# Gated attention and two feed-forward layers on one core: V's pooling sums move to VectorE, and the first tile's attention is laid out anew

## The chip, the cores and the metric

One core of one Trainium2 chip runs the whole program. The metric is the device time of one execution in microseconds (us); the median of several executions is compared.

## The reference

Inputs are q, k and v, 4 batches x 8 heads x 576 tokens x 64, and the weights of two feed-forward layers (512 to 2048 to 512).

```python
q_d, k_d, v_d = (a.reshape(B, H, 144, 4, D).mean(axis=3) for a in (q, k, v))
out_d = softmax(q_d @ k_d.T / 8) @ v_d            # pooled attention, repeated 4 times along the tokens
out_local = softmax(mask(q @ k.T / 8)) @ v        # only |i - j| < 4
x = (repeat(out_d, 4) + out_local)                # to 2304 x 512
h = x @ w_in;  x = (h * sigmoid(h)) @ w_out       # layer 1
h = x @ w_in2; out = elu(h) @ w_out2              # layer 2
```

## The kernel before, in words

**Tiles.** Layer 1 handles the 2304 tokens in eight tiles of 288 (half a batch), layer 2 in six of 384. Each float32 factor is split into a high and a low float16 part and three products are taken, so each output of `pe_hidden` (L836) and `pe_out1` (L891) needs three matmuls for each of its chunks. A tile's half of 16 hidden outputs is followed by a half of 4 output columns with 16 chunks each.

**Attention is woven in.** Attention for the tokens of tile t + 1 runs inside tile t. A pair of heads of a batch is a pair; a unit is two pairs; each tile does two units (base = 2t + 2) in ten steps: per unit two pooled steps (72 queries) and three local steps (two blocks of 96 queries with 102 keys each). A step is: scores on TensorE (L251), statistics on VectorE (`dve_stats`, L341), exponential on ScalarE (L364), reciprocal of the sums on VectorE (`dve_recip`, L389), normalisation of the probabilities on GpSimd (`pool_norm`, L401, in place, 72x288 or 96x408 elements), transpose on TensorE (`pe_turn`, L278), eviction on ScalarE (`act_turned`, L410), values on TensorE (L296), and on VectorE `dve_values` (L420), which writes the tokens into x_all. Buffers alternate by step.

**Places.** The order is written out by hand. A tile has 32 places, 0 to 15 behind each hidden output and 16 to 31 behind each quarter of an output column (12 matmuls). A `Plan` (L506) gives for each of the ten steps the place of each part: STEADY (L518) for tiles 1 to 6, OPENING (L519) for tile 0. Every engine walks the same places in its own queue: `pe_attention` (turn, values, scores in this order), `dve_attention` (pool, recip, stats, take), `act_attention` (evict, exp). Each hidden output also costs VectorE a gate (`dve_gate1`, L870, which frees the PSUM bank: TensorE's output f + 2 waits for it) and a low half (`dve_low`, L883), and ScalarE a tanh and a high half. The attention of the very first tile's tokens runs ahead of tile 0, in slots (L473 to L503).

**Pooling.** `dve_pool` (L324) sums q and, for the first half of a batch (hf = 0, odd tiles), also k over four tokens. V's rows are summed on GpSimd by `pool_v` (L446), three adds of 72x256 elements for each pair: before step 0 of an odd tile for the first unit's two pairs and before step 2 for the second's. Outside the slots they share one raw buffer, v_raw, so on SyncE each `load_rows` (L990) waits until the pair before it has been summed. SyncE's loads (L1034 to L1070) stand in one queue: what is behind a waiting load waits too.

**Weights.** Tile 0 also prepares w_out1: maxima by ScalarE or VectorE (L660, L626), the scale (L638, L644), then for each of eight chunks a high half on ScalarE (`act_weight_hi`, L667) and a low half on VectorE (`dve_weight_lo`, L674, 1024 elements, called a split here), at the places of L693 to L696. Output column d of tile 0 waits for chunks 2d and 2d + 1. w_in2 and w_out2 are looked at in tiles 1 and 2 and split from tile 3 on.

**Turn of tiles.** When the next tile's tokens are there, VectorE takes their maximum (`dve_tokens_max`, L788, 1152 elements; in tile 0 four parts, L777), TensorE spreads it over the partitions, and `dve_split` (L793) and `act_split` make the next tile's operand, while TensorE works through its last output column.

## Time and profile before

| | |
|---|---|
| median of 3 runs | 910.07 us (908.88 to 913.23) |
| the profiled execution | 909.59 us |
| its span in the trace | 907.8 us |
| TensorE, VectorE, ScalarE, GpSimd busy | 873.0, 504.5, 469.0, 104.2 us |
| granted clock of TensorE over the span | 0.998 of 2.4 GHz |

The profile is one execution. Busy time is the time in which an engine executes; what is left is waiting, and each wait is put down to the instruction that released it. The times in the trace count from the start of the span. The slots run until 38 us; tile 0 begins at 41.65, tiles 1 to 7 at 117.6, 179.8, 239.2, 301.7, 361.8, 423.3 and 482.4 us, and layer 2 at 529.7.

### The profile page before, as it was taken

To read this page: it belongs to the slowest core of one execution; us is meant where nothing else is said; L and a number is where in the kernel's file an instruction comes from. 1 tells how busy PE (TensorE), PEld (TensorE's weight loads), DVE (VectorE), ACT (ScalarE), POOL (GpSimd) and SP (SyncE) were. 2 spreads that over 40 slices of the span, in tenths; PEclk is the share of its full clock that TensorE was granted. 3 is DMA by queue.
4 is the path that set the end of the run, shared out by engine and by line. 5 is a ranking of instruction groups with operands and counts; after the bars stand their busy time and mean duration, and the time that the engine had idled before them with its cause. 6 is when DMAs were issued, how large, how long until landed. Compare 5 with 4: busy or idle time off the path is not lost.

```text
span 907.8 us, 17669 instructions
## 1 busy us (share of the span) xinstructions
PE 873.0 (96%) x6621; PEld 585.7 (65%) x6621; DVE 504.5 (56%) x1215; ACT 469.0 (52%) x1299; POOL 104.2 (11%) x139
## 2 busy tenths in 40 slices
PE   6888799999999999999999999999999999999998
PEld 4566577877778777777788865455464554554553
DVE  5887677384585774854734747155174173371540
ACT  4787557567565564653744655164173261451540
POOL 5202323013041023320210000000000000000000
PEclk9999999999999999999999999999999999999999
DMA  9803321614302224010000400000000000000000
GB/s 262 299 24 100 98 96 31 212 52 123 120 28 76 60 69 126 27 29 15 1 2 1 186 1 1 24 13 1 35 0 12 23 0 22 13 0 23 13 1 35
DMA packets 26534, 51.09 MB, mean 56 GB/s; under 512 B 1952, under 2 KB 9312, under 8 KB 26464
## 3 DMA queue, kind: packets, MB, share of 16 engines
q1 hardware_dynamic: 26464, 50.16, 17.4%
q8 instruction: 44, 0.72, 0.3%
q14 instruction: 26, 0.21, 0.1%
HBM read 45.43 MB, written 4.72 MB: 55 GB/s over the span
## 4 chain that ended last, share of the span: by engine, by line
PE 84%; DVE 8%; ACT 4%; issue 2%; POOL 1%; DMA 0%; SPq 0%; DVEq 0%; ACTq 0%; POOLq 0%
PE psum L850 36%; PE psum L953 21%; PE psum L901 19%; PE psum L319 2%; PE psum L272 2%; PE psum L292 2%; DVE g_words L887 1%; PE psum L265 1%; ACT prob L384 1%; DVE region L676 1%; PE psum L311 1%; POOL prob L406 1%; DVE g_words L334 1%; DVE gs L877 1%; DVE stat L397 1%
## 5 line engine op out<-in xcount | busy, mean ns | idle before, releaser
L850 PE MATMUL psum<-xs_words,region 128*128 128x288 f16 (+1 forms) x2688 | 388.7, 303 | 10.7 <-DVE gs L877 9.7
L850 PEld LDWEIGHTS psum<-xs_words,region 128*128 128x128 f16 x2688 | 258.1, 98 | 130.9 <-DVE gs L877 12.4
L901 PE MATMUL psum<-g_words,region 128*128 128x288 f16 x1536 | 202.4, 287 | 1.4 <-DVE region L676 1.4
L953 PE MATMUL psum<-region,g_words 128*128 128x512 f16 x864 | 188.3, 379 | 0.0
L901 PEld LDWEIGHTS psum<-g_words,region 128*128 128x128 f16 x1536 | 147.7, 98 | 39.7 <-DVE region L676 1.6
L953 PEld LDWEIGHTS psum<-region,g_words 128*128 128x128 f16 x864 | 84.6, 98 | 100.1
L934 DVE TENSOR_SCALAR region<-region 128x384 f32<-128x384 f32 x96 | 34.5, 360 | 136.9 <-ACT region L925 136.9
L406 POOL TENSOR_TENSOR prob<-prob,stat 96x408 f32<-96x408 f32 (+1 forms) x80 | 65.6, 820 | 327.5 <-DVE stat L399 327.5
L925 ACT ACTIVATE region<-psum,x_scl 128x384 f32<-128x384 f32 x96 | 55.8, 581 | 62.1 <-PE psum L850 62.1
L384 ACT ACTIVATE prob<-g_words,stat 96x102 f32<-96x102 f32 x192 | 70.1, 371 | 5.8 <-DVE stat L361 5.8
L962 ACT ACTIVATE region<-psum,x_scl 128x512 f32<-128x512 f32 x18 | 12.3, 682 | 111.0 <-PE psum L953 111.0
L887 DVE SCALAR_TENSOR_TENSOR g_words<-gs,g_words 128x288 f16<-128x288 f32 x128 | 67.6, 528 | 1.2 <-ACT g_words L867 1.2
L417 ACT ACTIVATE prob_t<-psum 102x384 f32<-102x384 f32 (+1 forms) x80 | 36.1, 452 | 59.5 <-PE psum L292 32.7
L940 DVE SCALAR_TENSOR_TENSOR region<-region,x_scl 128x384 f32<-128x384 f32 x96 | 59.4, 618 | 11.3 <-DVE region L934 0.2
L860 ACT ACTIVATE xs_words<-psum,x_scl 128x288 f32<-128x288 f32 x64 | 31.9, 499 | 57.6 <-PE psum L850 57.4
L827 ACT ACTIVATE xs_words<-x_all,x_scl 128x288 f16<-128x288 f32 (+5 forms) x30 | 22.5, 799 | 70.0 <-DVE x_scl L806 70.0
L867 ACT ACTIVATE g_words<-gs 128x288 f16<-128x288 f32 x128 | 55.6, 435 | 1.5 <-DVE gs L877 1.5
L887 DVE SCALAR_TENSOR_TENSOR g_words<-region,g_words 128x384 f16<-128x384 f32 x96 | 53.0, 552 | 0.0
L867 ACT ACTIVATE g_words<-region 128x384 f16<-128x384 f32 x96 | 50.2, 523 | 2.2 <-DVE region L940 2.2
L877 DVE SCALAR_TENSOR_TENSOR gs<-act,psum 128x288 f32<-128x288 f32 x64 | 29.1, 454 | 38.9 <-ACT act L860 38.3
L926 ACT ACTIVATE region<-psum 128x384 f32<-128x384 f32 x96 | 46.3, 483 | 0.0
L860 ACT ACTIVATE act<-psum,x_scl 128x288 f32<-128x288 f32 x64 | 31.7, 496 | 21.2 <-PE psum L850 20.7
(83 smaller groups left out, 738.3 us busy)
## 6 DMA issues: line engine op xcount, KB each, us to landing
x_all<-in_w_out SPq DMA_DIRECT2D x16, 512.0 KB, 8.1
x_all<-in_w_in SPq DMA_DIRECT2D x16, 512.0 KB, 5.8
region<-in_w_out SPq DMA_DIRECT2D x10, 512.0 KB, 7.6
region<-in_v_win SPq DMA_DIRECT2D x16, 306.0 KB
region<-in_k_t SPq DMA_DIRECT2D x8, 582.0 KB, 4.4
region<-in_q_t SPq DMA_DIRECT2D x16, 288.0 KB, 3.5
out<-region SPq DMA_DIRECT2D x18, 256.0 KB, 2.0
region<-in_w_in SPq DMA_DIRECT2D x8, 512.0 KB, 16.7
```

The costliest lines, as they stand in the source:

```text
L384: last = act.activation(prob[0:QB, s % 2, KW * n:KW * n + KW], s_sb[0:QB, s % 2, n, :], ACT.Exp, bias=stat[0:QB, s % 2, 0, n:n + 1], accum ...
L406: pool.tensor_tensor(own, own, stat[0:rows, s % 2, 3, 0:n].unsqueeze(2).broadcast_to([rows, n, w]), ALU.mult).then_inc(normed, 1)
L850: mm = pe.matmul(dst, w[:, a, f // FG, c, P * (f % FG):P * (f % FG) + P], xs[:, b, c, :], start=(c == 0 and (a, b) == (0, 0)), stop=(c == ...
L860: act.activation(act1[f % 2], psum[:, h_bank1[f % 2], 0:TILE1], ACT.Tanh, scale=x_col(HINV)).then_inc(acted, 1)
L867: act.activation(g[:, 0, f, :], gs[:, f % 2, :], ACT.Copy, scale=HSHIFT / 2 if layer == 0 else 1.0).then_inc(g_hi, 1)
L877: dve.scalar_tensor_tensor(out=gs1[:, f % 2, :], in0=act1[f % 2], scalar=1.0, in1=psum[:, h_bank1[f % 2], 0:TILE1], op0=ALU.add, op1=ALU.m ...
L887: dve.scalar_tensor_tensor(out=g[:, 1, f, :], in0=gs[:, f % 2, :], scalar=HSHIFT / 2 if layer == 0 else 1.0, in1=g[:, 0, f, :], op0=ALU.mu ...
L901: mm = pe.matmul(dst, w_out1_parts[:, a, d, f, :], g1[:, b, f, :], start=(f == 0 and (a, b) == (0, 0)), stop=(f == FC - 1 and (a, b) == PA ...
L925: act.activation(act2[:, f % 2, :], src, ACT.Exp, scale=x_col(HINV)).then_inc(acted, 1)
L926: act.activation(rel2[:, f % 2, :], src, ACT.Relu, scale=HSHIFT).then_inc(acted, 1)
L940: dve.scalar_tensor_tensor(out=gs2[:, f % 2, :], in0=own, scalar=x_col(GSCL), in1=rel2[:, f % 2, :], op0=ALU.mult, op1=ALU.add).then_inc(h ...
L953: mm = pe.matmul(dst, g2[:, b, f, P * o:P * o + P], w_out2_parts[:, a, f, :], start=(f == 0 and (a, b) == (0, 0)), stop=(f == FC - 1 and ( ...
```

## The change

GpSimd's `pool_norm` becomes `normalise`, which takes its engine; in tile 0 VectorE calls it right behind each reciprocal. For all units outside the slots V's sums are taken by VectorE (`dve_v`, two adds of 512 and 256 elements) at the places of V_AHEAD (in the tile before, for the tile after) and V_OWN; SyncE's loads stand in another order. The second pool of a steady tile moves from place 4 to 8, the places of OPENING and of w_out1's preparation are set anew, and in tiles 1 to 6 the tokens' maximum is taken in two halves, the first ahead of place 26.

```diff
--- before.py
+++ after.py
@@ -165,6 +165,7 @@
         mask_steps = sem("mask_steps")
         pooled = sem("pooled")
         v_halved = sem("v_halved")
+        v_added = sem("v_added")
         v_pooled = sem("v_pooled")
         scored = sem("scored")
         masked = sem("masked")
@@ -187,6 +188,7 @@
         w_hi = sem("w_hi")
         w_lo = sem("w_lo")
         x_parts = sem("x_parts")
+        x_halves = sem("x_halves")
         x_max = sem("x_max")
         x_spread = sem("x_spread")
         x_all_max = sem("x_all_max")
@@ -398,12 +400,12 @@
             dve.wait_ge(recip_steps, step + 1)
             dve.reciprocal(inv, total).then_inc(recipd, 1)
 
-        def pool_norm(pool, base, s, first):
+        def normalise(engine, base, s, first):
             u, par, i = unit_of(base, s)
             rows, n, w = (SPH, 2, SP) if i < DSTEPS else (QB, 4, KW)
-            pool.wait_ge(recipd, STEPS * u + i + 1)
+            engine.wait_ge(recipd, STEPS * u + i + 1)
             own = prob[0:rows, s % 2, 0:n * w].rearrange("p (n w) -> p n w", n=n)
-            pool.tensor_tensor(own, own,
+            engine.tensor_tensor(own, own,
                                stat[0:rows, s % 2, 3, 0:n].unsqueeze(2).broadcast_to([rows, n, w]),
                                ALU.mult).then_inc(normed, 1)
 
@@ -443,19 +445,27 @@
                 last = dve.tensor_tensor(dst, own, low.unsqueeze(2).broadcast_to([P, n * n4, FACTOR]), ALU.add)
             last.then_inc(o_used, 1)
 
-        def pool_v(pool, base, r, j, first):
-
-            u, par = base + r, r % 2
-            pair = pair_of(u, par, j)
-            raw = v_raw_first[2 * r + j] if first else v_raw
-            rows = [raw[0:SPH, :, f, :] for f in range(FACTOR)]
-            pool.wait_ge(vraw_in[2 * par + j], 32 * (u >> 2) + 32)
+        def pool_v(pool, r, j):
+
+            pair = 2 * r + j
+            rows = [v_raw_first[pair][0:SPH, :, f, :] for f in range(FACTOR)]
+            pool.wait_ge(vraw_in[pair], 32)
             pool.tensor_tensor(rows[0], rows[0], rows[1], ALU.add).then_inc(v_halved, 1)
             pool.tensor_tensor(rows[2], rows[2], rows[3], ALU.add).then_inc(v_halved, 1)
             pool.wait_ge(v_halved, 2 * pair + 2)
-            if not first:
-                pool.wait_ge(valued, STEPS * (u - 2) + DSTEPS)
-            pool.tensor_tensor(v_pool[0:SPH, par, j], rows[0], rows[2], ALU.add).then_inc(v_pooled, 1)
+            pool.tensor_tensor(v_pool[0:SPH, r, j], rows[0], rows[2], ALU.add).then_inc(v_pooled, 1)
+
+        def dve_v(dve, base, r, j):
+
+            u = base + r
+            dve.wait_ge(vraw_in[2 * r + j], 32 * (u >> 2) + 32)
+            dve.wait_ge(valued, STEPS * (u - 2) + DSTEPS)
+            n = 4 * (u >> 2) + 2 * r + j - PAIRS + 1
+            dve.tensor_tensor(v_raw[0:SPH, :, 0:2, :], v_raw[0:SPH, :, 0:2, :], v_raw[0:SPH, :, 2:4, :],
+                              ALU.add).then_inc(v_added, 1)
+            dve.wait_ge(v_added, n)
+            dve.tensor_tensor(v_pool[0:SPH, r, j], v_raw[0:SPH, :, 0, :], v_raw[0:SPH, :, 1, :],
+                              ALU.add).then_inc(v_pooled, 1)
 
         def pe_keep_warm(pe, n):
 
@@ -498,9 +508,9 @@
 
         def slot_pool(pool, k):
             if 0 <= k - 1 < SEG:
-                pool_norm(pool, 0, k - 1, True)
+                normalise(pool, 0, k - 1, True)
             if k in V_SLOT:
-                pool_v(pool, 0, V_SLOT.index(k) // 2, V_SLOT.index(k) % 2, True)
+                pool_v(pool, V_SLOT.index(k) // 2, V_SLOT.index(k) % 2)
 
 
         Plan = namedtuple("Plan", "scores turn values stats recip take pool exp evict")
@@ -515,11 +525,11 @@
             return Plan(scores, turn, values, scores, [e + 1 for e in exp], by_pair(bursts[2:], (1, 1)), pool, exp, turn)
 
         STEADY_BURSTS = [2, 6, 10, 14, 18, 22, 26]
-        STEADY = planned(STEADY_BURSTS, (1, 2), [0, 4], by_pair(STEADY_BURSTS, (1, 2)))
-        OPENING = Plan(scores=by_pair([12, 15, 18, 21, 24]), turn=[15, 16, 18, 19, 21, 22, 23, 24, 26, 27],
-                       values=by_pair([17, 21, 22, 25, 27]), stats=by_pair([12, 15, 18, 21, 24]),
-                       recip=[14, 15, 17, 18, 20, 21, 23, 24, 26, 27], take=by_pair([18, 21, 23, 25, 28]), pool=[9, 13],
-                       exp=[13, 14, 16, 17, 19, 20, 22, 22, 25, 26], evict=[15, 16, 18, 20, 21, 22, 23, 25, 26, 27])
+        STEADY = planned(STEADY_BURSTS, (1, 2), [0, 8], by_pair(STEADY_BURSTS, (1, 2)))
+        OPENING = Plan(scores=by_pair([12, 15, 16, 21, 22]), turn=[15, 16, 18, 19, 21, 22, 23, 24, 26, 27],
+                       values=by_pair([16, 21, 22, 24, 27]), stats=[12, 12, 15, 15, 18, 19, 21, 21, 24, 24],
+                       recip=[14, 15, 17, 18, 20, 21, 23, 24, 26, 27], take=[18, 19, 21, 21, 23, 23, 24, 24, 28, 28], pool=[10, 13],
+                       exp=[13, 14, 17, 17, 19, 20, 22, 22, 25, 25], evict=[15, 16, 18, 19, 21, 22, 23, 25, 26, 28])
 
         def plan_of(t):
             return OPENING if t == 0 else STEADY
@@ -536,12 +546,28 @@
             for s in steps_at(plan.scores, place):
                 pe_scores(pe, base, s, False, hf)
 
+        V_AHEAD, V_OWN = {0: [28], 2: [17, 22], 4: [17, 22]}, {1: [1, 5, 12], 3: [4, 12], 5: [4, 12]}
+
+        def dve_v_at(dve, t, place):
+            if place in V_AHEAD.get(t, []):
+                n = V_AHEAD[t].index(place)
+                dve_v(dve, 2 * t + 4, n // 2, n % 2)
+            if place in V_OWN.get(t, []):
+                n = len(V_AHEAD[t - 1]) + V_OWN[t].index(place)
+                dve_v(dve, 2 * t + 2, n // 2, n % 2)
+
         def dve_attention(dve, t, hf, place):
             base, plan = 2 * t + 2, plan_of(t)
+            dve_v_at(dve, t, place)
             for r in steps_at(plan.pool, place):
                 dve_pool(dve, base, r, False, hf)
+            if t < NT1 - 2:
+                for r in steps_at(STEADY.pool, place - 2 * FC):
+                    dve_pool(dve, base + 2, r, False, 1 - hf)
             for s in steps_at(plan.recip, place):
                 dve_recip(dve, base, s, False)
+                if t == 0:
+                    normalise(dve, base, s, False)
             for s in steps_at(plan.stats, place):
                 dve_stats(dve, base, s, False, hf)
             for s in steps_at(plan.take, place):
@@ -690,10 +716,10 @@
             pe.wait_ge(w_lo, lo_count(i, c))
 
 
-        HI0_AT, LO0_AT = [None] * 4 + [1, 2, 5, 9], [None] * 2 + [1, 2, 5, 7, 8, 10]
-        SEEN1_AT = [None, 0, 2, 3, 16, 17, 15, 19]
-        TOP1_AT, SPREAD1_AT, SCALE1_AT = [6, 20], [7, 20], [7, 20]
-        HI1_AT, LO1_AT = [11, 12, 15, 18, 20, 21, 23, 25], [14, 16, 18, 20, 22, 23, 26, 27]
+        HI0_AT, LO0_AT = [None] * 4 + [1, 4, 5, 9], [None] * 2 + [1, 3, 5, 7, 8, 10]
+        SEEN1_AT = [None] + [0, 2, 3, 16, 17, 15, 18]
+        TOP1_AT, SPREAD1_AT, SCALE1_AT = [4, 19], [6, 20], [9, 20]
+        HI1_AT, LO1_AT = [10, 14, 15, 18, 20, 21, 24, 25], [13, 15, 18, 19, 22, 23, 26, 27]
         SEEN_AT, TOP_AT, SPREAD_AT = [16, 17, 18, 20, 22, 24, 26, 28], 30, 2
         SPLIT2_AT = [16, 20, 24, 28]
 
@@ -784,6 +810,16 @@
             dve.wait_ge(x_parts, len(TOKEN_PARTS) * (t + 1))
             dve.tensor_reduce(x_col(XMAX), x_scl[:, XPART:XPART + len(TOKEN_PARTS)], AX.X,
                               ALU.max).then_inc(x_max, 1)
+
+        def dve_half_max(dve, t, half):
+
+            dve.wait_ge(o_used, SEG * t + STEPS * (half + 1))
+            dve.tensor_reduce(x_col(XPART + half), x_all[:, 2 * half:2 * half + 2, TILE1 * t:TILE1 * t + TILE1], AX.XY,
+                              ALU.max, apply_absolute_value=True).then_inc(x_halves, 1)
+
+        def dve_halves_max(dve, t):
+            dve.wait_ge(x_halves, 2 * t - 2)
+            dve.tensor_reduce(x_col(XMAX), x_scl[:, XPART:XPART + 2], AX.X, ALU.max).then_inc(x_max, 1)
 
         def dve_tokens_max(dve, layer, t):
             T = TILE1 if layer == 0 else TILE2
@@ -1048,15 +1084,12 @@
                         else:
                             sp.wait_ge(w_lo, lo_count(2, c - 2))
                         load_split(2, c)
-                if t % 2 == 1:
-                    load_rows(u - 2, 0, 1)
-                    load_windows(u - 1, 1, 0)
-                    load_rows(u - 1, 1, 0)
-                    load_rows(u - 1, 1, 1)
                 load_qk(u, 0, hf, False)
                 if hf == 0:
                     load_rows(u, 0, 0)
                 load_windows(u, 0, hf)
+                if hf == 0:
+                    load_rows(u, 0, 1)
                 if t in (1, 2):
                     for c in range(SLOTS2, WCH):
                         wait_seen(sp, t + 1, c - SLOTS2)
@@ -1066,8 +1099,11 @@
                         sp.wait_ge(w_lo, lo_count(2, c - 2))
                         load_split(2, c)
                 load_qk(u + 1, 1, hf, False)
-                if hf:
-                    load_windows(u + 1, 1, hf)
+                if hf == 0:
+                    load_rows(u + 1, 1, 0)
+                load_windows(u + 1, 1, hf)
+                if hf == 0:
+                    load_rows(u + 1, 1, 1)
             sp.wait_ge(h_ready, H1)
             for c in range(WCH):
                 load_split(3, c)
@@ -1172,9 +1208,11 @@
                         dve_part_max(dve, 1, part)
                     dve_parts_max(dve, 1)
                 else:
-                    places(0, FC)
-                    dve.wait_ge(o_used, STEPS * (2 * t + 4))
-                    dve_tokens_max(dve, 0, t + 1)
+                    places(0, 10)
+                    dve_half_max(dve, t + 1, 0)
+                    places(10, FC)
+                    dve_half_max(dve, t + 1, 1)
+                    dve_halves_max(dve, t + 1)
                 dve_split(dve, 0, t + 1, t + 1)
 
             for t in range(NT1 - 1):
@@ -1288,13 +1326,10 @@
             for k in range(SLOTS):
                 slot_pool(pool, k)
 
-            for t in range(NT1 - 1):
+            for t in range(1, NT1 - 1):
                 base = 2 * t + 2
                 for s in range(SEG):
-                    if s % 2 == 0 and s < PAIRS and t % 2 == 1:
-                        for j in range(2):
-                            pool_v(pool, base, s // 2, j, False)
-                    pool_norm(pool, base, s, False)
+                    normalise(pool, base, s, False)
 
 
 # ---- launch: one core; the host only lays the inputs out ----
```

## Rows read from the trace of the kernel before

**Rows 1.** The page: busy us of each engine, share of the span, instructions.
```profile
PE 873.0 (96%) x6621; PEld 585.7 (65%) x6621; DVE 504.5 (56%) x1215; ACT 469.0 (52%) x1299; POOL 104.2 (11%) x139
```

**Rows 2.** Busy us by stretch: both halves of tile 0, then tiles 2 and 3.
```profile
core 0: us, PE busy (x) PEld busy (x) DVE busy (x) ACT busy (x) POOL busy (x), PEclk, DMA share, GB/s
41.65:71.22 29.57, 25.97 (x202) 18.52 (x202) 24.14 (x51) 25.71 (x55) 0.00 (x0) 1.00 0.12 44
71.22:117.60 46.38, 37.60 (x373) 28.90 (x373) 30.79 (x82) 26.95 (x86) 12.80 (x13) 0.96 0.40 127
...
179.80:239.20 59.40, 59.39 (x573) 46.98 (x572) 34.34 (x102) 39.52 (x128) 10.49 (x14) 1.00 0.37 116
239.20:301.70 62.50, 60.09 (x575) 47.01 (x573) 43.36 (x107) 35.78 (x116) 13.94 (x19) 1.00 0.23 65
```

**Rows 3.** The same for the first halves of tiles 3 and 2.
```profile
239.20:272.50 33.30, 31.09 (x297) 23.92 (x295) 27.44 (x67) 20.48 (x71) 10.68 (x15) 1.00 0.10 30
179.80:210.50 30.70, 30.69 (x296) 23.89 (x295) 23.01 (x65) 20.05 (x71) 4.58 (x6) 1.00 0.19 64
```

**Rows 4.** Waits of TensorE in tile 3, then in tile 4: us, times, longest.
```profile
PE psum L850 <- DVE gs L877: 2.1, 3, 1.0
PE psum L683 <- DVE x_scl L790: 0.2, 1, 0.2
...
PE psum L683 <- DVE x_scl L790: 0.7, 1, 0.7
```

**Rows 5.** Timeline of tile 3: VectorE (start, duration), then GpSimd.
```profile
249.91 1.34 DVE L334 TENSOR_REDUCE g_words<-region 128x288 f32<-128x1152 f32 x1
...
257.39 0.45 DVE L887 SCALAR_TENSOR_TENSOR g_words<-gs,g_words 128x288 f16<-128x288 f32 x1
...
259.86 1.00 DVE L887 SCALAR_TENSOR_TENSOR g_words<-gs,g_words 128x288 f16<-128x288 f32 x1
260.79 1.51 DVE L397 TENSOR_SCALAR stat<-stat 96x4 f32<-96x4 f32 x1
...
260.62 0.82 POOL L458 TENSOR_TENSOR region<-region 72x256 f32<-72x256 f32 x1
261.41 0.86 POOL L406 TENSOR_TENSOR prob<-prob,stat 96x408 f32<-96x408 f32 x1
```

**Rows 6.** Waits of TensorE in tile 0's second half.
```profile
PE psum L292 <- POOL prob L406: 4.6, 3, 2.9
PE psum L289 <- POOL prob L406: 2.0, 1, 2.0
PE psum L901 <- DVE region L676: 1.4, 1, 1.4
PE psum L319 <- DVE x_all L443: 0.7, 1, 0.7
```

**Rows 7.** Timeline near tile 0's end: VectorE, GpSimd.
```profile
107.88 1.25 DVE L676 SCALAR_TENSOR_TENSOR region<-x_all,w_scl,region 128x1024 f16<-128x1024 f32 x1
...
108.04 1.82 POOL L406 TENSOR_TENSOR prob<-prob,stat 96x408 f32<-96x408 f32 x1 [3.05 <-DVE stat L399]
```

**Rows 8.** The stretch behind the 2.0 us wait; PEclk is the granted clock.
```profile
74.60:78.00 3.40, 3.40 (x18) 2.32 (x17) 3.33 (x6) 1.98 (x5) 0.00 (x0) 0.50 0.33 121
```

**Rows 9.** Groups by line and form: busy us, mean ns.
```profile
L356 DVE SCALAR_TENSOR_TENSOR g_words<-psum,region 96x408 f32<-96x408 f32 x48 | 27.5, 573 | 14.8 <-PE psum L272 13.5 <-PE psum L265 1.2
...
L676 DVE SCALAR_TENSOR_TENSOR region<-region,w_scl 128x1024 f16<-128x1024 f32 x16 | 20.1, 1280 | 3.4 <-ACT region L671 3.4
...
L790 DVE TENSOR_REDUCE x_scl<-x_all 128x1 f32<-128x1152 f32 x6 | 8.1, 1350 | 0.1
...
L780 DVE TENSOR_REDUCE x_scl<-x_all 128x1 f32<-128x576 f32 x2 | 1.5, 742 | 0.0
```

**Rows 10.** V's rows in tile 3: issue on SyncE, then the first GpSimd sum.
```profile
256.01 0.71 SPq L996 DMA_DIRECT2D region<-in_v_rows  x2
...
259.13 0.73 POOL L453 TENSOR_TENSOR region<-region 72x256 f32<-72x256 f32 x1 [3.15 <-DMA region<-in_v_rows]
```

## The prediction

> **What bounds the kernel now.** I read first the page, then busy time by stretch. TensorE is busy for 873.0 us, 96% of the span [rows 1]; only a stretch in which TensorE waits can pay. I cut the span at the first hidden matmul of each tile (first half: hidden layer; second half: output layer). The even tiles (2 stands for 2, 4 and 6) take 59.4 us with TensorE busy for all but 0.01 of it; I take 59.2 as the price of a tile's own work. The odd tiles (3 stands for 1, 3 and 5) take 62.5. Tile 0 takes 29.6 + 46.4 = 76.0, though its own work is only 59.2 plus two weight-scale matmuls, about 60.1: 16 us lie there. Tile 7 and layer 2 hold no attention, and the diff doesn't touch them [rows 2].
>
> Where the odd tiles lose time is their first half: 33.3 us in each of the three, against 30.7 in tile 2. VectorE is busy for 27.4 of the 33.3, against 23.0 of 30.7 [rows 3]. TensorE waits there for VectorE's gate (L877), 2.1 us in tile 3 and as much in 1 and 5; at the ends of tiles 3 and 4 it waits 0.2 and 0.7 for the tokens' maximum [rows 4]. In tile 3 VectorE has two pools (2.1 us each: 576 elements of q, then the 1.34 of k) in places 0 and 4, and around 260 us it is slow without more work: the low half takes 1.00 us and the 96x4 add 1.51, both while GpSimd runs the last sum of V and then a normalisation [rows 5].
>
> In tile 0's second half the waits are for GpSimd's normalisation (4.6 + 2.0 us), for a split weight chunk (1.4) and for x_all (0.7) [rows 6]. GpSimd is not busy there. Its normalisation starts just after a VectorE split (L676) has begun and takes 1.82 us (three of the ten are stretched, two to this), where the undisturbed one in tile 3 takes 0.86; the last one waits besides for an exponential that stands behind the last eviction and high half on ScalarE [rows 5, 7]. TensorE's granted clock also falls, to 0.50 (1.2 GHz) for 3.4 us, right behind the 2.0 us wait: half of 3.4, so 1.7 us of work lost [rows 8].
>
> **Part 1, tile 0.** Removed: ten normalisations on GpSimd and their hop. Added: the same on VectorE. No VectorE row has this form; between 288 elements with two SBUF inputs (0.45 us, the undisturbed low half) and the 1024-element split (1.28) a straight line gives 0.59 for 408 elements, and L356 with 408 elements takes 0.57, one input in PSUM [rows 5, 9]. I take 0.58, and 0.45 for 288: 6 x 0.58 + 4 x 0.45 = 5.3 us of VectorE's time. Bounds: 0.45 and 1.28 each, so 4.5 to 12.8. The first half had 5.4 us free on VectorE and the second 15.6 [rows 2]; two normalisations (0.9) and one split more (place 15 in place of 16, 1.2) go to the first.
>
> I laid out the second half from these durations, counted from TensorE's last hidden matmul, every engine in its own order. Of the old 46.4 us, 8.7 waits [rows 6] and 1.7 clock leave 36.0. What is late in the new layout:
> - The transpose of step 0 (place 15) needs its normalisation, which sits in VectorE's place 14 behind a pool, two splits and a reciprocal: 1.0 us.
> - The values of steps 0 and 1 now stand at place 16, right behind the transpose of step 1, so TensorE sits through ScalarE's eviction (0.4 us and two hops): 0.6.
> - The second output column needs weight chunk 2, split in place 18 behind two maxima (1024 elements, as long as a split), two reciprocals with normalisations, and the scores of step 4: 1.8 us late, against 1.4 before. This one stays.
> - Places 22, 24 and 27 again have values right behind their own transpose: 3 x 0.55 = 1.65.
>
> That is 5.1 us, so 41.1 in place of 46.4: gain 5.3. The two long waits at the end go because the exponentials of steps 8 and 9 now stand together in place 25, ahead of the last high half, and no normalisation can be held up by a split. In the first half TensorE is idle for 3.6 us [rows 2], most of it behind gates that wait for ScalarE's weight work; one high half less in place 2 takes part of that, the added 2.1 us of VectorE give most back: gain 0.3. Tile 0: 5.6.
>
> **Part 2, V's sums.** Removed: 12 x 3 GpSimd sums of some 0.73 us [rows 10]. Added: 12 x (512 + 256 elements) on VectorE; the same line gives 0.70 and 0.42, so 1.1 a pair and 13 us in all; bounds 0.9 (twice 0.45) and 2.6 (twice 1.28). One pair goes to tile 0's place 28 and two each to places 17 and 22 of tiles 2 and 4, where VectorE is idle for 25 of 59 us in tile 2 [rows 2]: nothing on the path. Three pairs go to tile 1 (places 1, 5, 12), two each to tiles 3 and 5 (4, 12). The first-half VectorE time of tile 3 becomes 27.4 + 2.2, less about 1.2 of stretching (0.55 on the low half, 0.6 of the 1.35 on the add; the rest is the normalisation's, which stays on GpSimd): 28.4.
>
> The second pool (2.1 us) moves from place 4 to 8. Place 4 then holds 1.1 in place of 2.1, and the statistics of place 6 (four instructions of 0.57, 2.2 us) no longer meet a VectorE that is behind; tiles 2 and 4 do the same place 6 without a wait. The scores that need this pool stand at place 10, and TensorE has a transpose in 7 and 8 as cover. I leave 0.4 us of gate waits in tiles 3 and 5, and 1.1 in tile 1, whose places 1 and 2 now hold 1.1 + 1.2 behind a pool. Gains: (2.1 - 1.1) + 2 x (2.1 - 0.4) = 4.4.
>
> **Part 3, the maximum in two halves.** Behind the last token stand 0.74 and a reduction over two values (some 0.2 with its hop) in place of 1.35 us [rows 9]: 0.4 sooner. That takes the 0.2 and 0.3 to 0.4 of the 0.7 [rows 4]: gain 0.6. The first half-maximum sits in place 26 of an idle stretch. The new loop of pools two tiles ahead issues nothing, since STEADY.pool holds 0 and 8 and a place less 32 is below 0.
>
> **Part 4, queues.** On SyncE every load of V's rows waits for the sum before it, and more stands behind it now: the second unit's q and k of tile 1 wait for place 28 of tile 0 (needed at place 8), four w_in2 chunks, issued before at the end of tile 0, wait for place 5 of tile 1; ScalarE reads the first at place 16, eleven places of at least 1.6 us later. GpSimd saw rows landed 3.1 us after their issue [rows 10]; between the sums of places 1 and 5 stand four gates with low halves (0.74 each) and statistics (1.2), 4.4 us. Cost nothing, margin 1.3 us. If that cover is gone, VectorE itself stops, not idle GpSimd.
>
> **Sum:** 5.6 + 4.4 + 0.6 = 10.6 us. The profiled execution took 909.6 and the median is 910.07, 0.5 apart, so either serves: 910.0 - 10.6 = 899.4.
>
> The stretch at 259 to 262 us is the Trainium skill's "SBUF — State Buffer", section "Who interferes with whom": a VectorE instruction with two SBUF inputs and a GpSimd instruction that reads SBUF exclude each other for the whole instruction, and whoever starts first holds the port. The rows agree: 1.82 us against 0.86 for the same normalisation. It speaks for part 1 and partly against part 2, since V's sums on VectorE can themselves hold up the normalisations that stay on GpSimd. By rows, such a normalisation starts up to 0.7 us late; its transpose comes two to three places later, over 3 us, so the sum doesn't change.
>
> **The rivals.** (a) Tile 0 gains little: its second half is chained through ScalarE and the splits, and a stall of over 2 us at places 15 to 20 brings the half clock back. For it: chunk 2 is late in my own layout, and VectorE, 24.1 busy of 29.6 us in the first half, has two added items before the turn of halves. Against it: the two last waits, 1.4 + 2.9, go by the order alone. Price: tile 0 gains 1.5 in place of 5.6, so 903.5.
> (b) More is gained: chunk 2 in time (1.8), step 0 in time (1.0), the odd tiles wholly like the even ones (2 x 0.4 + 1.1, and 0.2 a tile of hops, 2.5): 5.3 more, 894.1. For it: tiles 2 and 4 show that it can be. Against: 28.4 us of VectorE in a half of 31.
> (c) Slower: VectorE becomes the bound where its work was added. Place: the first halves of the odd tiles and tile 0. Price: all added VectorE time on the path, 5.3 + 1.2 in tile 0 and 7 x 1.1 = 7.7 in the odd tiles, less the 6.6 us of normalisation waits: 7.6 more, 917.6. It decides once VectorE's busy share of such a half passes some 95% (an estimate: 82% is what it has at 33.3 us, with waits), so that no gap can take the work; the odd halves would be at 89 to 92% (28.4 of 31 to 32), tile 1 highest. For it: TensorE already waits there for VectorE. Against: the pool leaves the crowded place 4.
> (d) No change within noise, from parts that cancel: nothing in the rows asks for it.
>
> **How the numbers follow.** Forecast 0.56, (a) 0.20, (b) 0.12, (c) 0.06, (d) 0.06. Measurements of this kernel tell 0.5%, 4.6 us, from no change, so faster is below 905.5: all of the forecast and (b), and three quarters of (a): 0.83. Same is the rest of (a), (d) and a little of (c): 0.12. Slower 0.05. The range takes in (b), (a) and the bounds of VectorE's durations on the forecast: with 0.8 us a normalisation, tile 0 loses 2 more. 893.5 to 906 leaves out (c) and the ends of (d).
>
> **What would show it.** Tile 0's second half at 41 us, with waits at places 15, 16, 20 and none over 1.5 us at the last two transposes; no row of L406 over 1 us; granted clock near 1 throughout tile 0. First halves of tiles 3 and 5 at 31 to 32 us, tile 1 at 32 to 32.5. GpSimd empty from 34 us to tile 1. The new sums at about 0.70 and 0.42 us, with no VectorE wait for a DMA before them. A wait of over 1 us for in_v_rows on VectorE, first halves still at 33, or a half clock in tile 0 would prove me wrong.

## The result, and the profile after

The changed kernel takes 897.14 us (median of 4 runs, 896.75 to 897.7), the kernel before 910.58 in the same comparison (4 runs, 908.88 to 913.23). The ratio is 0.9855, with a 95% interval of 0.983 to 0.988: faster by 13.4 us by the medians, where 10.6 were forecast. The two profiled executions, 909.59 and 897.7, are 11.9 us apart, and so are their spans, 907.8 and 895.9. The traces can explain 11.9; the rest is the spread of the runs.

Every run has its mean granted clock on record, and it tells how often TensorE stood at half clock. A stretch of 3.4 us, as in [rows 8], takes 3.4 / 2 / 900 = 0.002 from the mean: 0.998 is one such stretch, 0.996 two. A longer one, ahead of tile 0 (10.96 to 41.68 us in this trace, at 0.50), takes 0.017 more. So one of the changed kernel's four runs had no stretch in tile 0 or later (896.75 us) and three are read as one (897.1 to 897.7). Of the 24 runs of the kernel before that were made beside the experiments, 18 are read as two or more, where the profiled one has one. The gains by tile below belong to this one pair of executions.

The page of the kernel after, busy time by engine, to be read beside [rows 1]:

```profile
PE 870.4 (97%) x6621; PEld 585.7 (65%) x6621; DVE 517.3 (58%) x1261; ACT 467.9 (52%) x1299; POOL 67.0 (7%) x93
```

VectorE has 12.8 us more, GpSimd 37.2 less, TensorE the same 6621 instructions. Cut again at each tile's first hidden matmul, the tiles of before and after take, in us:

```text
tile                  0      1      2      3      4      5      6
before            75.97  62.00  59.46  62.45  60.08  61.47  59.15
after             69.72  60.88  59.45  60.42  59.20  59.96  59.14
gain               6.25   1.12   0.01   2.03   0.88   1.51   0.01
```

The sum is 11.8 us. Slightly over half lies in tile 0, 4.7 in the odd tiles, 0.9 in tile 4, nothing elsewhere.

Busy time by stretch of the kernel after, in the columns of [rows 2]: the halves of tile 0, the first halves of tiles 1 and 3, and the stretch of half clock.

```profile
41.57:70.14 28.57, 25.83 (x202) 18.59 (x202) 23.90 (x49) 24.60 (x54) 0.00 (x0) 1.00 0.13 45
70.14:111.29 41.15, 37.13 (x372) 29.68 (x373) 36.42 (x96) 27.57 (x87) 0.00 (x0) 0.96 0.30 92
111.29:143.44 32.15, 30.79 (x295) 23.45 (x292) 28.24 (x69) 20.26 (x71) 4.57 (x6) 1.00 0.31 105
231.62:263.26 31.64, 30.82 (x297) 23.91 (x294) 27.46 (x70) 20.20 (x71) 4.58 (x6) 1.00 0.17 54
...
72.40:75.80 3.40, 3.40 (x27) 2.49 (x25) 2.76 (x9) 2.81 (x5) 0.00 (x0) 0.51 0.34 122
```

In tile 0's second half VectorE is now busy for 36.42 of 41.15 us, 88%, where it was 30.79 of 46.38 [rows 2]. And the half clock is still there: again 3.4 us at 1.2 GHz, again right behind a wait of 2.0 us [rows 8].

The waits of TensorE in tile 0's second half, after:

```profile
PE psum L291 <- DVE prob L408: 2.0, 1, 2.0
PE psum L937 <- DVE region L702: 0.8, 1, 0.8
PE psum L321 <- DVE x_all L445: 0.7, 1, 0.7
PE psum L321 <- ACT prob_t L419: 0.3, 1, 0.3
```

and in tiles 1 to 6:

```profile
PE psum L886 <- DVE gs L913: 2.5, 7, 0.5
...
```

The long waits for GpSimd are gone [rows 6]; the largest, 2.0 us at the first transpose, is now VectorE's. The gates cost 2.5 us in all three odd tiles together, where tile 3 alone had 2.1 [rows 4], and nothing waits for the tokens' maximum.

VectorE's timeline around that first transpose (start, duration), which stands at 72.12 us on TensorE:

```profile
68.64 0.74 DVE L332 TENSOR_REDUCE q_pool<-region 128x144 f32<-128x576 f32 x1
69.30 1.27 DVE L702 SCALAR_TENSOR_TENSOR region<-x_all,w_scl,region 128x1024 f16<-128x1024 f32 x1
70.49 0.45 DVE L913 SCALAR_TENSOR_TENSOR gs<-act,psum 128x288 f32<-128x288 f32 x1
70.86 0.45 DVE L923 SCALAR_TENSOR_TENSOR g_words<-gs,g_words 128x288 f16<-128x288 f32 x1
71.23 0.16 DVE L399 TENSOR_SCALAR stat<-stat 72x2 f32<-72x2 f32 x1
71.42 0.16 DVE L401 RECIPROCAL stat<-stat 72x2 f32<-72x2 f32 x1
71.61 0.45 DVE L408 TENSOR_TENSOR prob<-prob,stat 72x288 f32<-72x288 f32 x1
```

The pool and the split stand ahead of the first step's normalisation in one queue without a gap. Places 13 and 14 of VectorE, not the chain through ScalarE, make TensorE wait.

The new instructions, by line and form (busy us, mean ns):

```profile
L464 DVE TENSOR_TENSOR region<-region 72x512 f32<-72x512 f32 x12 | 8.5, 710 | 0.4 <-DMA region<-in_v_rows 0.4
L467 DVE TENSOR_TENSOR region<-region 72x256 f32<-72x256 f32 x12 | 6.0, 496 | 0.4
L408 DVE TENSOR_TENSOR prob<-prob,stat 96x408 f32<-96x408 f32 x6 | 3.5, 579 | 0.2
L408 DVE TENSOR_TENSOR prob<-prob,stat 72x288 f32<-72x288 f32 x4 | 1.8, 454 | 0.1
```

The sizes taken (0.58 and 0.45 for the normalisations, 0.70 and 0.42 for V's sums) hold to within a few hundredths; V's means hold some sums stretched by GpSimd, the undisturbed ones take 0.68 and 0.42.

### The profile page after: what moved, and what is told of

Its sections match the earlier page's. It is cut to its first block, busy times and chain, and to the rows that moved or that the text cites. A ratio compares the mean times of both kernels' runs of the same rounds, so it can differ in the third digit from the quotient of the medians.

```text
span 895.9 us, 17669 instructions
## 1 busy us (share of the span) xinstructions
PE 870.4 (97%) x6621; PEld 585.7 (65%) x6621; DVE 517.3 (58%) x1261; ACT 467.9 (52%) x1299; POOL 67.0 (7%) x93
## 4 chain that ended last, share of the span: by engine, by line
PE 84%; DVE 6%; ACT 4%; issue 3%; DMA 2%; SPq 1%; ACTq 0%; DVEq 0%
PE psum L886 35%; PE psum L989 21%; PE psum L937 20%; PE psum L321 2%; DMA region<-in_w_in 2%; PE psum L274 2%; PE psum L294 1%; DVE g_words L923 1%; ACT prob L386 1%; DVE gs L913 1%; DVE g_words L336 1%; PE psum L267 1%; PE psum L313 1%; DVE region L702 1%; PE psum L291 1%
## 5 line engine op out<-in xcount | busy, mean ns | idle before, releaser
L408 POOL TENSOR_TENSOR prob<-prob,stat 96x408 f32<-96x408 f32 (+1 forms) x70 | 55.5, 794 | 386.7 <-DVE stat L401 386.7
L976 DVE SCALAR_TENSOR_TENSOR region<-region,x_scl 128x384 f32<-128x384 f32 x96 | 59.4, 618 | 11.8 <-DVE region L970 1.1
```

The source lines that it names most:

```text
L408: engine.tensor_tensor(own, own, stat[0:rows, s % 2, 3, 0:n].unsqueeze(2).broadcast_to([rows, n, w]), ALU.mult).then_inc(normed, 1)
L976: dve.scalar_tensor_tensor(out=gs2[:, f % 2, :], in0=own, scalar=x_col(GSCL), in1=rel2[:, f % 2, :], op0=ALU.mult, op1=ALU.add).then_inc(h ...
```

## The experiments

Each kernel is the changed one with one edit, of which the main lines are shown, with long lists cut by dots. Tile lengths are read as above; the ratios are against the kernel before. A trace resolves about 0.1 us inside tile 0, the medians of total time about half a microsecond at best. But a trace is one execution, with the stretches of half clock that it happened to have; and the medians also hold the time ahead of tile 0, which no edit touches and which varied from 41.2 to 43.65 us between the traces. In tile 0 both are therefore given. In tiles 1 to 6 the traces agree within 0.02 us wherever no edit falls, and carry the argument alone.

### The first tile alone

`tile0_only` keeps the new tile 0 and undoes the rest: V's sums on GpSimd with the old order of loads, the second pool at place 4, one maximum.

```diff
-        STEADY = planned(STEADY_BURSTS, (1, 2), [0, 8], ...)
+        STEADY = planned(STEADY_BURSTS, (1, 2), [0, 4], ...)
-            dve_v_at(dve, t, place)
-                    dve_half_max(dve, t + 1, 1)
-                    dve_halves_max(dve, t + 1)
+                    dve_tokens_max(dve, 0, t + 1)
+                        for j in range(2):
+                            pool_v(pool, base, s // 2, j, False)
```

> Tile 0 as in the changed kernel (normalisation on VectorE, new places), tiles 1 to 6 as in the kernel before (V's sums on GpSimd, pool at places 0 and 4, one maximum, loads in the old order). Theory 1, the parts add up: tile 0 stays within 0.5 us of the 69.7 of the changed kernel, tiles 1, 3, 5 are back at 62.2, 62.5 and 61.5, tile 4 at 60.1, and the span is 895.9 + 5.8 = 901.7 us. Rival, the parts lean on each other (the first sum of V in place 28 and the later loads of q, k and w_in2 matter to tile 0): tile 0 differs from 69.7 by over 1 us.

Measured: 902.65 us, ratio 0.9909 (0.9889 to 0.9928), span 901.1. Tile 0 takes 69.63 us, as in the full change; tiles 1, 3 and 5 take 61.80, 62.29 and 61.42, as before. So the parts add up. The granted clock stayed full in this tile 0, though the first transpose waited the same 2.0 us; in return weight chunk 2 was waited for 1.8 us in place of 0.85. The same length with and without the half clock was the first sign that the clock is mostly hidden here. It is no clean price: in this kernel GpSimd's V sums hold VectorE up from 85.6 us on, as the last section shows.

### Who normalises in tile 0

`norm_gpsimd` gives the normalisations of tile 0 back to GpSimd and keeps the new places.

```diff
                 dve_recip(dve, base, s, False)
-                if t == 0:
-                    normalise(dve, base, s, False)
-            for t in range(1, NT1 - 1):
+            for t in range(NT1 - 1):
```

> The changed kernel with tile 0's normalisations back on GpSimd, all places new. Theory 1, the engine matters, since a split that has begun keeps GpSimd's normalisation out: two or more of the ten rows take over 1.3 us, and tile 0 takes 72 to 74 us in place of 69.7, span 898 to 900. Rival, the new places alone make tile 0's gain: tile 0 within 0.7 us of 69.7 and span within 0.7 of 895.9.

Measured: 898.89 us, 0.9862 (0.9837 to 0.9887). Tile 0: 70.77 us, 1.05 more than with VectorE, between the two theories and in neither's bounds. The span, 899.0, lies where theory 1 had it, but 2.1 of its 3.1 us more stand ahead of tile 0, which begins at 43.65 us in place of 41.57. The waits in tile 0:

```profile
PE psum L291 <- POOL prob L408: 2.2, 1, 2.2
PE psum L294 <- POOL prob L408: 1.1, 2, 0.9
...
```

GpSimd's timeline near the end of this tile 0:

```profile
102.60 1.82 POOL L408 TENSOR_TENSOR prob<-prob,stat 96x408 f32<-96x408 f32 x1 [3.40 <-DVE stat L401]
104.73 1.92 POOL L408 TENSOR_TENSOR prob<-prob,stat 96x408 f32<-96x408 f32 x1 [0.31 <-DVE stat L401]
```

The last two normalisations are stretched by VectorE's splits just as in [rows 7], to 1.82 and 1.92 us. But the exponentials now stand earlier, so the transposes of these two steps wait for 0.22 us in all, where one alone had waited 2.9 [rows 6]. The collision is real, and the new places hide it. That VectorE normalises at all is worth 1.05 us of the 6.25 in this pair of traces, both with a half clock in tile 0. The other runs leave that figure open to both sides: 900.83 (the profiled one) and 900.23 us with a mean clock that leaves one stretch in tile 0 or later, 897.56 and 897.1 with one that leaves none, and how long the time ahead of tile 0 was is known for the profiled one only. At a mean clock of 1.0 it is 897.1 against 896.75 for the changed kernel, some 0.4 us by one run of each; by the medians it is 1.75.

### What the places do

`old_places` has VectorE normalise, at the attention and weight places of before.

```diff
-        OPENING = Plan(scores=by_pair([12, 15, 16, 21, 22]), ...)
+        OPENING = Plan(scores=by_pair([12, 15, 18, 21, 24]), ...)
-        HI1_AT, LO1_AT = [10, 14, 15, ...], [13, 15, 18, ...]
+        HI1_AT, LO1_AT = [11, 12, 15, ...], [14, 16, 18, ...]
```

with the other lists of both groups as before, too.

> The changed kernel with tile 0's places and weight places of the kernel before, normalisation still on VectorE. Theory 1, engine and order each give a part: the wait at the last transpose stays near 1 us or more because the exponential of step 9 stands behind the eviction of step 8, tile 0 takes 71.5 to 73.5 us, span 897.7 to 899.7. Rival A, the places make nearly all: tile 0 at 75 or more, span over 901. Rival B, the engine makes nearly all: tile 0 below 70.5.

Measured: 902.41 us, 0.9919 (0.9895 to 0.9943). Tile 0: 76.38 us, 0.4 more than before, as rival A had it. The edit takes the waits for GpSimd away and makes TensorE wait for splits that now come later, and the clock falls twice. TensorE's timeline:

```profile
79.33 3.02 PE L937 MATMUL psum<-g_words,region 128*128 128x288 f16 x12 [2.41 <-DVE region L702]
87.06 1.64 PE L937 MATMUL psum<-g_words,region 128*128 128x288 f16 x12 [1.43 <-DVE region L702]
...
108.22 0.54 PE L294 MATMUL psum<-ident,prob 96*102 96x96 f32 x4 [1.58 <-DVE prob L408]
```

and its stretches of half clock:

```profile
79.40:82.80 3.40, 3.40 (x16) 2.28 (x15) 2.61 (x6) 0.00 (x0) 0.00 (x0) 0.50 0.55 154
110.10:113.50 3.40, 3.40 (x17) 2.17 (x15) 2.47 (x9) 0.00 (x0) 0.00 (x0) 0.50 0.32 97
```

The twelve matmuls at 79.33 take 3.02 us and the same twelve at 87.06 take 1.64: that is what the half clock looks like in a row.

Whether the engine alone gains something at the old places stays open. This trace has two stretches of half clock against one in the trace of before, and it is one of the slower executions (903.99 us). Three of the five took 902.33 to 902.41, with a mean clock that leaves one stretch. The other tiles gain 11.8 - 6.25 = 5.6 us of the 910.73 that the kernel before took in this comparison, so an engine without any effect would give about 905.1; the median is 902.41. By the interval of the ratio the engine gives between -0.4 and 4.0 us.

Two more kernels split the places: `opening_only` has the new OPENING with the weight places of before, `weights_only` the reverse.

```diff
 # opening_only
-        HI1_AT, LO1_AT = [10, 14, 15, ...], [13, 15, 18, ...]
+        HI1_AT, LO1_AT = [11, 12, 15, ...], [14, 16, 18, ...]
 # weights_only
-        OPENING = Plan(scores=by_pair([12, 15, 16, 21, 22]), ...)
+        OPENING = Plan(scores=by_pair([12, 15, 18, 21, 24]), ...)
```

> The changed kernel with the new attention places of tile 0 but the old places of the weight work. Theory 1, the attention's places bring the end of tile 0 in order (exponentials of steps 8 and 9 together) and the weight places the middle (chunk 2 in time): each gives about half of the 6.7 us, tile 0 at 72 to 74. Rival, the weight places are what counts and the attention's give under 1.5 us: tile 0 at 75 or more.

> The changed kernel with the old attention places of tile 0 and the new places of the weight work. Theory 1: tile 0 at 72 to 74.5, with the wait of the last transpose still 1.2 us or more. Rival, the attention's places are what counts: tile 0 at 75 or more.

Measured: `opening_only` 898.84 us, 0.9874 (0.9859 to 0.9889), tile 0 70.52; `weights_only` 902.23 us, 0.9908 (0.9893 to 0.9923), tile 0 75.51 with two stretches of half clock. So, with VectorE normalising, tile 0 in the traces and the median of all runs:

```text
tile 0 in us          weight places old   weight places new
attention old                     76.38               75.51
attention new                     70.52               69.72

median of runs in us  weight places old   weight places new
attention old                    902.41              902.23
attention new                    898.84              897.14
```

In the traces the attention's places give 5.8 to 5.9 us and the weights' 0.8 to 0.9; by the medians 3.6 to 5.1 and 0.2 to 1.7. The traces with the old attention places both have two stretches of half clock, while their medians come from runs of which some have one, so the traces put the attention's part high. Either way it is the larger, and "half each" fell. Between 76.38 and 70.52 the rows add up: the waits for splits fall from 3.8 to 2.4 us (1.4), the 1.8 for the last transposes go, and so do both half clocks (2 x 1.7 = 3.4); that is 6.6, less 0.8 of small waits that take their place (L274, L321 and L709): 5.8. That the new places keep the clock up is no chance of one trace: all four runs of `opening_only` had a mean clock of 1.0, and all five of `old_places` had at least one stretch of half clock. The waits of `opening_only`:

```profile
PE psum L937 <- DVE region L702: 2.4, 2, 1.5
...
PE psum L274 <- DVE g_words L358: 0.3, 1, 0.3
PE psum L321 <- ACT prob_t L419: 0.3, 1, 0.3
PE psum L709 <- DVE w_top L668: 0.2, 1, 0.2
```

### What the half clock costs

`filler` gives TensorE twelve matmuls without use, 1.47 us, ahead of the first transpose, where it would wait anyway.

```diff
             for s in steps_at(plan.turn, place):
+            if t == 0 and place == plan.turn[0]:
+                words = ident[:, :].bitcast(F16)
+                for _ in range(12):
+                    pe.matmul(psum[:, y_bank1[1], 0:2 * P], words[:, 0:P], words, start=True, stop=True)
```

The added lines stand ahead of the loop over the turns.

> The changed kernel with twelve float16 matmuls of 256 columns (results not read) put on TensorE ahead of the first transpose of tile 0, inside its 2.0 us wait; the granted clock should then hold. Theory 1, VectorE is the chain from place 12 to place 20 of tile 0 and the half clock is hidden behind it: no half clock in tile 0, the wait for weight chunk 2 grows from 0.85 to 1.4 to 1.9 us, and tile 0 stays within 0.6 us of 69.7. Rival, the half clock is on the path: tile 0 at 67.7 to 68.5 and the wait for chunk 2 not over 1.0.

Measured: 897.15 us, 0.9846 (0.9826 to 0.9865); tile 0 69.09 us, 0.63 less. TensorE's timeline:

```profile
69.97 1.47 PE L545 MATMUL psum<-ident 128*128 128x256 f16 x12
72.12 0.44 PE L291 MATMUL psum<-ident,prob 72*72 72x72 f32 x4 [0.68 <-DVE prob L408]
...
83.99 1.64 PE L941 MATMUL psum<-g_words,region 128*128 128x288 f16 x12 [1.80 <-DVE region L706]
```

The transpose still begins at 72.12, the clock stays full, and TensorE, now 1.7 us ahead, waits 1.80 us for chunk 2 in place of 0.85 (it begins at 83.99, not 84.62). Of 1.7 us of lost work VectorE hides about 1.1; 0.63 is what the half clock costs in this pair of traces. What is left of it comes because VectorE's next scores, too, come from the slowed TensorE: its second split starts 0.63 us earlier here. Theory 1 had the wait right and tile 0 just outside its 0.6 us. The changed kernel's own runs fit, 896.75 us at a mean clock of 1.0 and 897.1 to 897.7 with one stretch, but the total times alone would not show it: `filler` stays at 897.05 to 897.21 with its full clock.

The Trainium skill, "TensorE: Matmul & The Clock Gate", section "Terms", puts the penalty of such a stretch at its length times the share of pulses that is withheld. For 3.4 us at half clock that would be 1.7 us. That is the work lost, as in the rows; the time lost was 0.63 us in this place.

### Chunk 2, and VectorE's load

`chunk2_early` takes the split of chunk 2 a place earlier, to 17, and w_out1's fifth maximum two places later; `filler_chunk2` has both edits.

```diff
-        SEEN1_AT = [None] + [0, 2, 3, 16, 17, 15, 18]
+        SEEN1_AT = [None] + [0, 2, 3, 16, 19, 15, 18]
-        ..., [13, 15, 18, 19, 22, 23, 26, 27]
+        ..., [13, 15, 17, 19, 22, 23, 26, 27]
```

> The changed kernel with the split of weight chunk 2 in place 17 in place of 18, and the maximum over chunk 5 in place 19 in place of 17, so a maximum of 1.2 us no longer stands ahead of chunk 2 on VectorE. Theory 1, VectorE's queue ahead of chunk 2 is the chain: the 0.85 us wait goes and tile 0 takes 68.8 to 69.2. Rival, the work that moves behind is late in its turn (the second scale in place 20 and the high halves that wait for it): tile 0 within 0.3 of 69.7 or longer.

> The filler and the early chunk 2 together. Theory 1, with the wait for chunk 2 taken away the clock's half comes onto the path, so the two gains only come together: tile 0 at 67.6 to 68.4 us. Rival, VectorE's later queue takes it all back: tile 0 at 69.0 or more.

Measured: `chunk2_early` 896.97 us, 0.9844 (0.9825 to 0.9863), tile 0 68.93; `filler_chunk2` 897.15 us, 0.985 (0.983 to 0.9871), tile 0 68.94. The first number lies where the theory had it, but not for its reason: the clock stayed full in this execution, so its neighbour is `filler`, at 69.09, and the edit alone is worth 0.16. The second lies just under its rival's bound of 69.0. The waits of `chunk2_early`:

```profile
PE psum L291 <- DVE prob L408: 2.0, 1, 2.0
PE psum L709 <- DVE w_top L668: 1.2, 1, 1.2
...
```

The wait for chunk 2 has turned into one of 1.2 us for the top of the weights' maxima, which VectorE computes behind it. Both edits together gain no more than either alone. VectorE is the bound here: reordering it passes the delay on.

`hybrid` takes work from VectorE instead: GpSimd normalises steps 2, 3 and 4 of tile 0. `hybrid_filler` adds the filler.

```diff
+        ON_GPSIMD = (2, 3, 4)
-                if t == 0:
+                if t == 0 and s not in ON_GPSIMD:
+                    if s - 1 in ON_GPSIMD:
+                        dve.wait_ge(normed, STEPS * (base + s // STEPS) + s % STEPS)
-            for t in range(1, NT1 - 1):
-                for s in range(SEG):
+            for t in range(NT1 - 1):
+                for s in ON_GPSIMD if t == 0 else range(SEG):
```

> The changed kernel with tile 0's normalisations of steps 2, 3 and 4 on GpSimd, where no split of VectorE is under way when they start; steps 0, 1 and 5 to 9 stay on VectorE. Theory 1, VectorE's queue binds tile 0 from place 12 on, without a gap: 1.0 to 1.5 us of it go, the wait for chunk 2 falls to 0.3 or less, and tile 0 takes 68.3 to 69.2 us; the three GpSimd rows take under 0.95 us. Rival, the chain there is latency (exponential, reciprocal, normalisation, transpose), not VectorE's load, and GpSimd's 0.3 us more each lengthens it: tile 0 at 69.7 or more.

> The same with the filler matmuls ahead of the first transpose, so that the clock holds. Theory 1: with less on VectorE more of the half clock is on the path; against hybrid, where that shows a half clock in tile 0, 0.6 to 1.3 us less, tile 0 at 67.5 to 68.5. Rival: within 0.3 us of hybrid.

Measured: `hybrid` 896.25 us, 0.9845 (0.9831 to 0.9859), tile 0 69.81; `hybrid_filler` 896.53 us, 0.9857 (0.9836 to 0.9878), tile 0 68.19. In `hybrid` the wait for chunk 2 is gone and the three GpSimd rows take 0.86 us each, as theory 1 had it, yet tile 0 is no shorter, as its rival had it. TensorE's waits of over 0.8 us in its timeline, and its half clock:

```profile
72.80 0.45 PE L291 MATMUL psum<-ident,prob 72*72 72x72 f32 x4 [1.99 <-DVE prob L408]
...
88.52 0.54 PE L294 MATMUL psum<-ident,prob 96*102 96x96 f32 x4 [0.86 <-POOL prob L408]
```

```profile
73.66:77.06 3.40, 3.40 (x24) 2.24 (x21) 3.14 (x8) 2.43 (x5) 0.00 (x0) 0.50 0.23 84
```

With the filler, the same kernel has full clock and a tile 0 shorter by 1.62 us, more than the 0.6 to 1.3 expected, against 0.63 where VectorE was full. So the rival's reason, a chain of latencies, is not what kept `hybrid` long. Its own five runs fit: 895.9, 895.94 and 896.25 us at full clock, 897.64 and 898.49 (the profiled one) with one stretch, 1.4 to 2.6 more. The price of a half clock depends on who is behind: relieve VectorE, and TensorE's slow 3.4 us lie on the path. The filler is no guarantee: one of five runs of `hybrid_filler` took 900.59 us at a mean clock of 0.981, which leaves room for a stretch behind the long one. 68.19 is the shortest tile 0 of all traces, but over the whole program the medians of the changed kernel, `filler`, `chunk2_early`, `hybrid` and `hybrid_filler` lie between 896.25 and 897.15 us and their ratios between 0.9844 and 0.9857, with overlapping intervals. None is shown to be the better kernel.

### V's engine against the pool's place

`v_gpsimd` gives V's sums (and the old order of loads) back to GpSimd; `pool4` moves the second pool back to place 4 alone.

```diff
 # v_gpsimd
-            dve_v_at(dve, t, place)
+                        for j in range(2):
+                            pool_v(pool, base, s // 2, j, False)
 # pool4
-        STEADY = planned(STEADY_BURSTS, (1, 2), [0, 8], ...)
+        STEADY = planned(STEADY_BURSTS, (1, 2), [0, 4], ...)
```

> The changed kernel with V's sums back on GpSimd in the odd tiles (before steps 0 and 2, old order of the loads), pool still at places 0 and 8. Theory 1, the odd tiles gained by the pool's place, and V's sums cost VectorE about what GpSimd's port took from it (2.2 us added, 1.2 removed): first halves of tiles 3 and 5 within 0.5 us of the changed kernel's, span 895.4 to 897.4. Rival, the shared port is the cause: each odd tile is 1 us or more longer, span 899 or more.

> The changed kernel with the second pool of the steady tiles back in place 4 (V's sums stay on VectorE). Theory 1, the place of the pool makes the odd tiles' gain: tiles 3 and 5, where a sum of V then shares place 4 with the pool (1.1 + 2.1 us), take 62 us or more, as before the change, tile 1 61.8 or more; the even tiles within 0.1 of the changed kernel's; span 899.5 to 901.5. Rival, taking V's sums off GpSimd makes it: tiles 3 and 5 within 0.5 of 60.4 and 60.0.

Measured: `v_gpsimd` 898.54 us, 0.9863 (0.9843 to 0.9883); `pool4` 902.41 us, 0.9907 (0.9885 to 0.9928). With `tile0_only`, which has both parts undone (and one maximum), they make a square:

```text
tiles 1, 3, 5 in us    pool at 4             pool at 8
V on GpSimd            61.80 62.29 61.42     60.53 60.80 60.40
V on VectorE           62.32 61.81 61.46     60.88 60.42 59.96
```

The pool's place gives 1.0 to 1.5 us in each odd tile, 4.3 in all with V on VectorE and 3.8 with V on GpSimd. (`tile0_only` also has the whole maximum, so the 3.8 holds the maximum's share in these tiles, too.) V's engine costs 0.35 in tile 1, which has three pairs' sums, and gives 0.38 and 0.44 in tiles 3 and 5: 0.5 us net at the new place, and nothing at the old one (0.08 lost). The gate waits in tiles 1 to 6 say the same: 6.3 us before, 6.6 in `pool4`, 2.6 in `v_gpsimd`, 2.5 after. `pool4`:

```profile
PE psum L886 <- DVE gs L913: 6.6, 8, 1.3
```

## Why the prediction came out as it did

The time fell inside the range and nearest the forecast case: 2.3 us below it, 3.0 above case (b). Rival (a)'s stall and half clock did come, without its price. Some steps of the forecast did not hold.

**Tile 0, second half: the sum held, its terms did not.** Forecast 41.1 us, measured 41.15. By the same account as in the prediction, of the 46.4 us of before 8.7 were waits and 1.7 the clock; now 3.8 are waits and 1.7 the clock. The terms: the first transpose was put at 1.0 us late and waited 2.0, since the pool and the split ahead of its normalisation run back to back; chunk 2 was put at 1.8 and cost 0.85 (1.80 where the clock holds); the values that stand behind their own transpose were put at 0.6 + 1.65, and the only row for them is one of 0.3; the 0.7 for x_all stayed and had been left out.

**The step that failed is the clock.** The prediction counted the 1.7 us of lost work as gained, and said that a half clock in tile 0 would prove it wrong. It is there, for the same 3.4 us, behind a 2.0 us wait that stands again at the same place. That the half's total was met to 0.05 us is luck, since the errors cancel: TensorE's 1.7 us are mostly spent where it would otherwise wait for chunk 2, and `filler` puts their price at 0.63.

**The reason given for the gain was half wrong.** The prediction led with the hop to GpSimd and the stretched 1.82 us. The normalisation's engine is worth 1.05 us with the new places in the traces, and some 0.4 by two runs at full clock; with the old places its worth is not settled. The attention's places are worth 5.8 to 5.9 us in the traces and 3.6 to 5.1 by the medians. The prediction did say that the two last waits go by the order alone; `norm_gpsimd` and `old_places` show that this was the main term. Which of OPENING's single entries does it was not taken apart further.

**Tile 0, first half:** 28.57 us against 29.57, 1.0 gained where 0.3 was forecast: a term sized too small. No run took it apart.

**Odd tiles:** forecast 4.4, measured 4.7. The prediction gave 33.3 us for the first half of each; tile 5's took 32.7 (361.61 to 394.35 us), which changes no term. That V's move is neutral and the pool's place carries the gain is what `pool4` and `v_gpsimd` show. First halves came out at 32.15, 31.64 and 31.23 us, within what the text gave. The stretching was overrated in its going: where a normalisation of GpSimd meets VectorE's low half, that one still takes 0.74 to 0.95 us, since these normalisations stayed.

**The maximum:** forecast 0.6; tile 4 alone gained 0.88. The end of tile 4 after, in VectorE's timeline:

```profile
344.32 1.28 DVE L702 SCALAR_TENSOR_TENSOR region<-x_all,w_scl,region 128x1024 f16<-128x1024 f32 x1
345.51 0.75 DVE L817 TENSOR_REDUCE x_scl<-x_all 128x1 f32<-128x576 f32 x1
346.29 0.15 DVE L822 TENSOR_REDUCE x_scl<-x_scl 128x1 f32<-128x2 f32 x1
```

and before, with GpSimd's:

```profile
353.81 1.75 DVE L676 SCALAR_TENSOR_TENSOR region<-x_all,w_scl,region 128x1024 f16<-128x1024 f32 x1
354.44 1.71 POOL L454 TENSOR_TENSOR region<-region 72x256 f32<-72x256 f32 x1
355.49 1.34 DVE L790 TENSOR_REDUCE x_scl<-x_all 128x1 f32<-128x1152 f32 x1
```

The halved maximum gives 1.34 - 0.90 = 0.44 us, as worked out. The other part was missed: before, a V sum of tile 5 ran ahead on GpSimd and stretched the split ahead of the maximum from 1.28 to 1.75. That part doesn't need V on VectorE. `v_gpsimd` has V's sums on GpSimd and the halved maximum, and its tile 4 takes 59.19 us, as in the changed kernel; `tile0_only`, with V on GpSimd and the whole maximum, takes 59.99. In `v_gpsimd` the same sum begins just behind the split, not ahead of it, and is the one held up:

```profile
345.18 1.28 DVE L683 SCALAR_TENSOR_TENSOR region<-x_all,w_scl,region 128x1024 f16<-128x1024 f32 x1
345.32 1.72 POOL L455 TENSOR_TENSOR region<-region 72x256 f32<-72x256 f32 x1 [4.21 <-DMA region<-in_v_rows]
```

No run undid the maximum alone; between these two kernels the second pool's place differs as well, but with the pool back at place 4 alone (`pool4`) tile 4 takes 59.20.

**Queues:** the one wait of VectorE for V's rows is 0.44 us, at place 22 of tile 2, not at place 5 of tile 1 where the margin was thinnest. VectorE is idle there, and it costs nothing.

**Rival (c)** put the limit at some 95% busy. In tile 0's second half VectorE stands at 88%, and at that share further edits already turned one wait into another. It had the right engine and place, but VectorE became the bound inside a shorter tile, not a longer one.

**Left open:** the first transpose waited 2.0 us in six kernels of the same places; the clock fell behind it in the changed kernel, `v_gpsimd`, `pool4` and `hybrid` (and behind 2.2 us in `norm_gpsimd`), and held in `tile0_only` and `chunk2_early`. The mean clocks of the other runs say more. By them, one stretch at least came in three of four runs of the changed kernel, in all four of `pool4`, in two of four of `v_gpsimd` and two of five of `hybrid`, and in none of the four of `tile0_only` and of `chunk2_early`, which differs from the changed kernel only behind this wait. What decides it isn't known. It is a reason not to read differences below 0.6 us in tile 0, or 1.6 where VectorE is not full, without looking at the granted clock.

## What to carry to other kernels

Before moving an operation off a slow engine, ask whether the operation or its place in the order makes the wait: here the same operation on GpSimd, stretched as before, cost only 1 us more than on VectorE once its inputs came earlier, while the places gave 3.6 us or more. Before believing such a price from two traces, look at the spans and mean clocks of the other runs: two stretches of half clock in one trace against one in the other are enough to hide what the engine alone may give. A dip of TensorE's clock costs its lost work only where TensorE is the one that is late; look at which wait stands next behind the dip, since it takes in part of the loss or none. And when an engine is nearly full in a stretch (88% here), expect reordering to move its waits rather than to remove them.
